# The lead-in of a fused convolution and two-layer MoE kernel: tail taps on TensorE, other work placed elsewhere

### What does this kernel compute?

```python
# attn: softmax over the 7 taps, then a causal convolution, one set of taps per head
w = softmax(weight)                                   # 8 heads x 7 taps
out = np.einsum('hk,bskhg->bshg', w, x_unf)           # x: 4 x 4096 x 192
# layer 1 on 16384 x 192
h = x @ w_in                                          # 192 x 2048
x = (h * np.cos(h)) @ w_out                           # 2048 x 192
# layer 2
h = x @ w_in2
out = (h * np.clip(h + 3.0, 0.0, 6.0) / 6.0) @ w_out2
```

### What was edited?

TensorE convolves all seven tail taps of tiles 0 and 1 (four before, the other three by GpSimd), and the first two main taps of tile 1 in slots 1 and 2. The unread matmuls go, and the upper units left of a slot are issued in the next one. The last main tap of tile 0, its high and its low part are made in two halves, in two banks. ScalarE copies the halos of the first two tiles and makes the first two main taps of tile 2. Weight pieces 4 and 5 change places, pieces 2 and 3 are loaded before the wait for the first transpose, and casts and splits move to other slots.

```diff
-                  Piece(0, IN, W, FF, 3, 0, 5), Piece(0, OUT, 0, QUARTER, 2, 0, 4),
+                  Piece(0, OUT, 0, QUARTER, 2, 0, 4), Piece(0, IN, W, FF, 3, 0, 5),
...
-        HIGH_BY_DVE = {0: {0: 6, 1: 7, 3: 8, 5: 9, 6: 10}, 1: {0: 11, 2: 12, 4: 13, 6: 14}}
+        HIGH_BY_DVE = {0: {0: 6, 1: 7, 3: 8, 5: 9}, 1: {0: 10, 1: 11, 2: 12, 4: 13, 7: 14}}
...
-        PE_TAPS = 4
+        SECOND_BY_PE, THIRD_BY_ACT = 2, {2: 0, 7: 1}
+        HALF = TOK // 2
...
-        CONV_BEFORE = 2
-        CONV_FIRST = [2, 2, 3, 4, 5, 7, 7, 7, 7]
-        CONV_SECOND = [0, 0, 0, 1, 1, 1, 1, 1, 3]
-        CONV_THIRD = [3, 5, 7, 9, 10, 12, 14, 14, 14]
+        CONV_FIRST = [2, 2, 3, 4, 5, 6, 7, 7, 7]
+        CONV_SECOND = [2, 2, 2, 2, 2, 2, 2, 2, 4]
+        CONV_THIRD = [4, 6, 8, 10, 12, 14, 14, 14, 14]
...
-        TWIN_1, TAIL_1, LOW_TAIL_1, HIGH_1, LOW_1 = 1, 2, 2, 4, 5
+        KEEP_1, TWIN_1, TAIL_1, LOW_TAIL_1, HIGH_1, LOW_1 = 0, 1, 2, 2, 5, 6
...
-        LOW_TAIL_AT = {"drained": 5, "handed": 1}
-        SPLIT_DRAINED = 4
+        LOW_TAIL_AT = {"drained": 6, "handed": 1}
+        SPLIT_DRAINED, TAIL_DRAINED, TWIN_DRAINED = 4, 5, 6
...
             sp.dma_start(w_soft[:, :], weight).then_inc(w_loaded, 16)
-            load_main(0, range(1))
...
-            load_main(0, range(1, 2))
-            for n in range(2):
+            load_main(0, range(2))
+            for n in range(4):
                 load_piece(n)
             sp.wait_ge(x_turned, 1)
             load_main(1, range(P // BLK))
-            for n in range(2, LOADED_FIRST):
+            for n in range(4, LOADED_FIRST):
...
-            def unread(rows, bank):
-                pe.matmul(bank[:, :], win_hi[L1][rows, 0:P], win_hi[L1][rows, 0:TOK], start=True, stop=True)
...
+            def convolve_second(t):
+
+                pe.wait_ge(diag_ready, TAPS + t + 1)
+                if t == 0:
+                    pe.wait_ge(x_turned, 2)
+                last = pe.matmul(acc[1][:, :], diagonal_main(t), xT[:, t:t + TOK], start=t == 0,
+                                 stop=t == SECOND_BY_PE - 1)
+                if t == SECOND_BY_PE - 1:
+                    last.then_inc(second_begun, 1)
+
+            def rest_of_upper(i, ph, q):
+
+                if 0 < q <= LAG and i < 4:
+                    first_upper(5 + i, ph, q - 1, ph.base + q - 1)
+                if 0 < q <= SECOND_BY_PE and i == 4:
+                    convolve_second(q - 1)
+
             def alone(ph, q):
 
-                for i in range(14):
+                for i in range(10):
+                    rest_of_upper(i, ph, q)
                     if i < 9:
                         first_lower(i, ph, q, ph.base + q)
-                    else:
-                        unread(LOW, acc_tail[0])
                     if i >= 5:
                         first_upper(i - 5, ph, q, ph.base + q)
-                    elif q > 0:
-                        unread(UP, acc[0])
...
-                for t in range(PE_TAPS):
+                for t in range(TAPS):
...
-                    if ph.setup == 1 and q == SPLIT_DRAINED:
-                        act.wait_ge(acc_read, ph.number)
-                        split_high(L2, L2)
+                    if ph.setup == 1:
+                        if q == SPLIT_DRAINED:
+                            act.wait_ge(acc_read, ph.number)
+                            split_hi(in_f[L2][:, :], L2)
+                        if q == TAIL_DRAINED:
+                            split_tail(in_ftail[L2][:, :], L2)
+                        if q == TWIN_DRAINED:
+                            split_twin(in_ftail[L2][:, :], L2)
+                        if q in THIRD_BY_ACT:
+                            tap_third(THIRD_BY_ACT[q])
...
-            dve.wait_ge(tails_convolved, 1)
-            dve.wait_ge(rest_step, 2 * (TAPS - PE_TAPS) - 1)
-            dve.tensor_tensor(acc_tail[1][:, :], acc_tail[1][:, :], in_f[L2][:, :], ALU.add).then_inc(tails_summed, 1)
-            split_low_main(acc[0][:, :], L2, 0)
-            split_low_tail(acc_tail[1][0:DT, :], L2, 0)
-            keep_halo(0)
-            dve.wait_ge(halo_ready, 4)
+            conv_first_last()
+            split_low_first()
+            dve.wait_ge(halo_ready, 5)
             turn_main(1)
-            keep_halo(1)
-            for t in range(CONV_BEFORE):
-                conv_first(1, t)
...
-            for t in range(PE_TAPS, TAPS):
-                src, scalar = xT_tail[:, t:t + TOK], taps[:, TAIL, t:t + 1]
-                rest, more = in_f[L2][:, :], in_f[L1][:, :]
...
```

More of the change, by code:

```diff
@@ L199, in conv_moe_kernel @@
         diag_ready = sem("diag_ready")
-        rest_step = sem("rest_step")
-        tails_summed = sem("tails_summed")
+        second_begun = sem("second_begun")
+        third_begun = sem("third_begun")
+        first_half = sem("first_half")
+        last_half = sem("last_half")
         tails_convolved = sem("tails_convolved")
@@ L268, in conv_moe_kernel @@
         FIRST_PIECE_OF = {0: {0: 1, 2: 3, 4: 6}, 2: {0: 11, 4: 13}}
-        OUT_PIECES = {0: [5, 7, 8, 9], 2: [14, 15, 16, 17]}
-        HIGH_BY_DVE = {0: {0: 6, 1: 7, 3: 8, 5: 9, 6: 10}, 1: {0: 11, 2: 12, 4: 13, 6: 14}}
+        OUT_PIECES = {0: [4, 7, 8, 9], 2: [14, 15, 16, 17]}
+        HIGH_BY_DVE = {0: {0: 6, 1: 7, 3: 8, 5: 9}, 1: {0: 10, 1: 11, 2: 12, 4: 13, 7: 14}}
         HIGH_IN = {2: {0: 15, 2: 16, 4: 17}}
@@ L273, in conv_moe_kernel @@
         BY_ACT = [n for n in range(len(PIECES)) if n not in BY_DVE]
-        LOW_FIRST = 6
+        LOW_FIRST, LOW_GATE = 6, 5
         LOW_IN = {1: 6, 2: 7, 4: 8, 6: 9, 8: 10, 10: 11, 12: 12, 14: 13, 16: 14, 18: 15, 20: 16, 22: 17}
@@ L304, in diagonal, with first_bank, diagonal_main @@
         def diagonal(t):
-            return oT[:, t * P:(t + 1) * P]
+            return oT[:, t * P:(t + 1) * P] if t < 4 else sum_tail[:, (t - 4) * P:(t - 3) * P]
+        def first_bank(half):
+            return acc[0] if half else acc_tail[0]
+        def diagonal_main(t):
+            return in_f[L2][:, t * P:(t + 1) * P]
         def chunk_of(buf, q, half):
@@ L352, in steps_before @@
                 return TAPS * i
-            return len(STEPS) * (i - 1)
+            return len(STEPS) * (i - 1) - SECOND_BY_PE - (0 if isinstance(i, int) and i == 2 else len(THIRD_BY_ACT))
         def splits_convolved(ph, q):
@@ L475, in source_waits @@
             def source_waits(ph, q):
+                if q == 0 and ph.setup == 0:
+                    return
                 if ph.setup in FIRST_PIECE_OF and q in FIRST_PIECE_OF[ph.setup]:
                     pe.wait_ge(wlo_done, FIRST_PIECE_OF[ph.setup][q] + 1)
-                if q == 0 and ph.setup == 0:
-                    pe.wait_ge(hi_ready[ph.source], 1)
-                elif q == 0:
+                if q == 0:
                     pe.wait_ge(lo_ready[ph.source], 2 * splits_of(ph))
@@ L485, in split_waits @@
             def split_waits(n):
+                if n == 0:
+                    pe.wait_ge(whi_done, 1)
+                    pe.wait_ge(hi_ready[L2], 1)
                 if n == 1:
                     pe.wait_ge(lo_ready[L2], 1)
+                if n == 2:
+                    pe.wait_ge(wlo_done, 1)
                 if n == 3:
+                    pe.wait_ge(whi_done, 2)
                     pe.wait_ge(lo_ready[L2], 2)
                 if n == 4:
+                    pe.wait_ge(wlo_done, 2)
                     pe.wait_ge(twin_ready[L2], 1)
@@ L600, in phase @@
                     for i in range(TURNS):
+                        if ph.setup == 0:
+                            rest_of_upper(i, ph, q)
                         lower(i, ph, q, ph.base + q, mix_of(ph, q))
@@ L667, in convolve_tails @@
                 pe.wait_ge(halo_ready, 2)
-                for t in range(PE_TAPS):
+                for t in range(TAPS):
                     pe.wait_ge(diag_ready, t + 1)
                     last = pe.matmul(acc_tail[1][:, :], diagonal(t), xT_tail[:, t:t + TOK], start=t == 0,
-                                     stop=t == PE_TAPS - 1)
+                                     stop=t == TAPS - 1)
                 last.then_inc(tails_convolved, 1)
@@ L749, in weight_high, with keep_main_halo, keep_tail_halos, tap_third @@
                 act.activation(dst, src, ACT.Copy).then_inc(whi_done, 1)
+            def keep_main_halo(i):
+                act.wait_ge(x_turned, i + 1)
+                act.activation(halo_at(halo, i + B), xT[:, TOK:], ACT.Copy).then_inc(halo_ready, 1)
+            def keep_tail_halos():
+                act.wait_ge(x_tail_turned, 2)
+                for i in range(2):
+                    act.activation(halo_at(halo_tail, i + B), xT_tail[i * DT:(i + 1) * DT, TOK:],
+                                   ACT.Copy).then_inc(halo_ready, 1)
+            def tap_third(n):
+                act.wait_ge(halo_ready, 4 * 2 + 2)
+                t, part = STEPS[n]
+                src, dst = (xT, in_f[L1]) if part == MAIN else (xT_tail[0:DT, :], in_ftail[L1])
```

(85 more changed lines are left out.)

### Where does the old version spend its time?

How to read it: one execution, slowest core, us unless ns; L and a number is a source line. 1 busy time by engine, 2 the same in 40 slices (tenths; PEclk the granted TensorE clock), 3 DMA queues, 4 the chain that set the end, 5 groups by cost and what they waited for, 6 DMA issues and landing times.

```text
span 2240.3 us, 56702 instructions
## 1 busy us (share of the span) xinstructions
PE 2225.2 (99%) x19507; PEld 2201.1 (98%) x19507; DVE 1830.3 (82%) x2504; ACT 1729.5 (77%) x2834; POOL 1517.6 (68%) x1072
## 2 busy tenths in 40 slices
PE   8999999999999999999999999999999999999999
PEld 6899999999999999999999999999999999999998
DVE  7978888888888888888888888888888888888854
ACT  6777777887777877778777788777787777877775
POOL 8976676666666666666666666666666666666664
PEclk9999999999999999999999999999999999999999
DMA  4110000000000000000000000000000000000001
GB/s 97 53 20 16 15 0 14 14 14 14 7 7 14 14 14 14 0 14 14 14 14 1 13 14 14 14 8 6 14 14 14 14 0 14 14 14 7 3 6 23
DMA packets 208556, 33.14 MB, mean 15 GB/s; under 512 B 203136, under 2 KB 207232, under 8 KB 208512
## 3 DMA queue, kind: packets, MB, share of 16 engines
q1 hardware_dynamic: 205344, 32.14, 8.1%
q10 hardware_dynamic: 3168, 0.39, 0.1%
HBM read 19.92 MB, written 12.58 MB: 15 GB/s over the span
## 4 chain that ended last, share of the span: by engine, by line
PE 96%; DVE 2%; ACT 1%; POOL 0%; issue 0%; DVEq 0%; ACTq 0%; POOLq 0%
PE h_ps L458 46%; PE acc L465 30%; PE acc_tail L472 20%; DVE gate L850 1%; ACT pre L711 0%; ACT pre L701 0%; ACT g_hi L715 0%; DVE pre L839 0%; DVE wtail_hi L942 0%; POOL in_f L1131 0%; DVE wout L942 0%; DVE acc L927 0%; POOL in_f L1133 0%; PE h_ps L662 0%; DVE win_hi L942 0%
## 5 line engine op out<-in xcount | busy, mean ns | idle before, releaser
L1079 POOL TENSOR_TENSOR g_lo<-gate,g_hi 128x512 fp32r<-128x512 f32 x1024 | 1470.3, 1457 | 707.5 <-ACT g_hi L715 706.8
L465 PE MATMUL acc<-g_hi,wout 64*128 64x512 f32 x4096 | 1416.8, 386 | 0.0
L458 PE MATMUL h_ps<-in_hi,win_hi 64*128 64x512 f32 x2048 | 792.3, 387 | 8.1 <-POOL wtail_lo L1099 5.7
L458 PE MATMUL h_ps<-in_lo,win_hi 64*128 64x512 f32 x2048 | 791.3, 387 | 0.0
L458 PE MATMUL h_ps<-in_hi,win_lo 64*128 64x512 f32 x2048 | 791.3, 387 | 0.0
L472 PE MATMUL acc_tail<-g_lo,wout 64*128 64x512 f32 x2048 | 791.3, 386 | 0.0
L458 PE MATMUL h_ps<-in_tail,wtail_hi 64*128 64x512 f32 x2048 | 790.8, 386 | 0.0
L472 PE MATMUL acc_tail<-g_hi,wout 64*128 64x512 f32 x2048 | 790.8, 386 | 0.0
L465 PE MATMUL acc<-g_lo,wout 64*128 64x512 f32 x2048 | 790.4, 386 | 0.0
L465 PEld LDWEIGHTS acc<-g_hi,wout 64*128 64x128 f32 x4096 | 753.1, 184 | 3.3 <-issue 0.9
L715 ACT ACTIVATE g_hi<-gate 128x512 fp32r<-128x512 f32 x1024 | 623.4, 631 | 113.2 <-DVE gate L853 53.4
(11 more groups left out here) (111 smaller groups left out, 2387.3 us busy)
## 6 DMA issues: line engine op xcount, KB each, us to landing
out_dram<-o_blk SPq DMA_DIRECT2D x128, 64.0 KB, 1.8
x_in<-in_x SPq DMA_DIRECT2D x126, 64.0 KB, 2.2
blk_tail<-in_x SPq DMA_DIRECT2D x62, 64.0 KB, 2.2
out_dram<-blk_tail SPq DMA_DIRECT2D x62, 64.0 KB, 1.8
stage<-in_moe_w_out SPq DMA_DIRECT2D x7, 384.0 KB, 3.3
stage<-in_moe_w_in SPq DMA_DIRECT2D x3, 512.0 KB, 4.4
stage<-in_moe_w_in SPq DMA_DIRECT2D x6, 256.0 KB, 4.1
pre<-in_moe_w_in SPq DMA_DIRECT2D x2, 256.0 KB, 4.1
```

Of the source, the lines that this page charges most:

```text
L458: return pe.matmul(chunk_of(h_ps, q, half), w, x, start=start, stop=stop)
L465: return pe.matmul(acc[pair][:, :], wout[layer][rows, 2 * q + half, cols], g[rows, :], start=start, stop=stop)
L1079: pool.tensor_tensor(chunk_of(g_lo, q, half), chunk_of(gate, q, half), chunk_of(g_hi, q, half).bitcast(F32), ALU.subtract).then_inc(glo_re ...
```

### How fast was the old version?

| what | value |
|---|---|
| median of three runs | 2241.71 us |
| the profiled execution: its own time, its span | 2241.99 us, 2240.3 us |
| PE matmul, busy | 2225.2 us (99%) |
| PE weight load, busy | 2201.1 us (98%) |
| VectorE (DVE), busy | 1830.3 us (82%) |
| ScalarE (ACT), busy | 1729.5 us (77%) |
| GpSimd (POOL), busy | 1517.6 us (68%) |
| mean granted clock of TensorE | 0.998 |
| share of PE in the chain that ended last | 96% |

### Did it help?

The edit hardly moved the run time (-0.29%).

The changed kernel takes 2235.47 us (median of nine executions, 2235.00 to 2236.28), beside 2241.86 us for the kernel before, measured with it. The ratio is 0.9971, with a 95% interval of 0.9961 to 0.9981: 6.4 us faster. The profiled execution took 2235.08 us over a span of 2233.4 us, 6.9 us less than the span before. It is one of the quicker of the nine, so the spans differ by half a microsecond more than the medians do.

The account below looks back on a forecast made before the run. The prediction took TensorE to bound the kernel, the change acting on the lead-in before it is fed without gaps: 2241.7 - 4.8 (earlier steady work) - 0.1 (work behind) = 2236.8 us, between 2234.6 and 2239.3.

Parts of the forecast that it names:

- GpSimd's taps and the low weight pieces hold the first slot: Lead-in: GpSimd sums three tail taps until 13.8 us, then makes low pieces; changed, pieces ready by 11.3, TensorE's taps end 13.7.
- The first result near 17.0 us, the steady work 4.8 us sooner: First slot: result near 17.0 us instead of 21.5, second half another 0.3 earlier, chain to the 29.05 us gate unchanged.
- The warm clock: First slot: TensorE, at granted clock 0.50 after idling before, is warm after the change; no separate size given.
- I count 0.1 us for all of it: Behind the lead-in: moving a tap, weight casts and splits gains 0.1 us in all, against 2.2 us lost in three gate waits.
- The moved splits and casts shorten one wait and lengthen another: Behind the lead-in: gate waits shorten, but later low splits hold the next phase's first slot nearly as long; within the 0.1 us.
- The other side: no unread matmuls, idle time, a cold clock: First slots: TensorE idles one to two us, then 10 us at half pace; 4.9 gained, 6 lost, 2243 us; slower 0.03.

### Why the prediction came true, and which step of it was off

The main cause is the lead-in. Before the change TensorE stood idle from 11.1 to 16.8 us, because three tail taps on GpSimd kept it from making the low weight pieces, and after that pause it ran at half its clock until about 22.3 us (granted clock 0.50 from 16 to 22 us, 0.92 from 22 to 24). Now TensorE does these taps itself, starts the first slot at 13.76 us at full clock, and the gate that releases the fourth slot comes 4.5 us sooner. With the lead-in changed and all later work in its old places, the kernel took 2236.80 us against 2241.84: about 5.0 of the 6.4 us. The unread matmuls were not taken out by themselves, so what that part of the lead-in is worth is not shown.

- **GpSimd's taps and the low weight pieces hold the first slot.** Right. With the taps on TensorE, the low pieces that the first slot needs were ready at 11.2 us, and TensorE's taps ended at 13.8 us (forecast: 11.3 and 13.7, from 0.43 us per instruction).
- **The first result near 17.0 us, the steady work 4.8 us sooner.** Right in kind, a little too much: the result was read at 17.36 us, and the way from there to the gate became 0.4 us shorter (forecast: 0.3), so the gate came 4.5 us earlier, in a second profile of the same kernel 3.8 us. That second profile reached TensorE's full pace 1.5 us later, and the tap matmuls, now on the path, ended later with it. Moving the tail taps alone shortened the span by 2.1 us, VectorE's halo copies and two taps standing in the way, and took 2238.79 us in the median. With the new load order as well it was 4.2 us of span and 2237.82 us. With the rest of the new lead-in (two taps of tile 1 on TensorE, halos on ScalarE, halves of the last tap) it was 4.7 us and 2236.80 us; these parts were not tried one by one.
- **The warm clock.** The prediction used it but gave it no term. Filling only the idle time with unread matmuls, so that nothing is made earlier, took 2238.71 us: 3.1 us of gain, so the clock is a large part of what the lead-in gives. This does not add up with the shares above, since both shorten the same chain. The Trainium skill says, in "TensorE: Matmul & The Clock Gate", section "What's actually happening", that half rate is the default, that activity releases it, and that the moment of release varies from run to run. The traces agree: one kernel, unaltered, reached full pace at 8.9 and at 10.4 us, and its span differed by 0.7 us.
- **"I count 0.1 us for all of it", the work behind the lead-in.** This term failed; it is about 2.4 us (6.9 us between the spans less 4.5 at the gate that releases the fourth slot; 6.2 less 3.8 in the second profile). The larger part, 1.2 to 1.4 us, are the first two convolution steps of the third tile (tap 0 of its main and tap 0 of its tail channels; the section on the change calls them two main taps, which is not exact), which ScalarE now makes. With them back on VectorE the kernel took 2236.76 us against 2235.61 unaltered beside it, and a span of 2235.5 against 2234.1. The prediction did not price that they leave VectorE. From 50 to 90 us VectorE sets the pace through its gates: one tap of 1.48 us, with GpSimd at work beside it, put the next gate 1.4 us further back. The other part, 1.1 us, came without any new place of the later work: with the lead-in changed alone, the lead grew from 3.6 us at that gate to 4.7 us in the span. Two casts of VectorE took 0.55 and 0.56 us there instead of 1.32 and 1.28, and the lead grew by 0.3 us behind the first and by 0.7 us behind the second; where only the idle time was filled they took 1.34 and 1.27 us in the profiled execution, and the lead did not grow. In the kernel before, the first cast began at 30.91 us inside a subtraction of GpSimd (30.52 to 31.81) and ended behind it; the short one began before GpSimd's subtraction, which took 1.55 us instead of 1.29. So the earlier start seems to have changed also which of the two engines waits for the other. That the casts are the reason fits these traces, but was not tried by itself.
- **The moved splits and casts shorten one wait and lengthen another.** Right, as far as tried. Before, TensorE waited 2.2 us for gates from 30 to 130 us; in the changed kernel it waited 1.5 us there for low splits. With splits, casts and the third tile's taps put back the kernel took 2236.80 us, with those taps alone put back 2236.76 us: with the taps on VectorE, placing splits and casts in other slots gave nothing that can be measured. Whether ScalarE could make the taps without those new places was not tried.
- **The other side: no unread matmuls, idle time, a cold clock.** It did not happen. The first slots' own units, some without a partner in the other row half, and the two main taps of tile 1 kept TensorE busy for all of 16 to 24 us, and the clock stayed at 1.00. A wait can cost the clock here, however: in the kernel with only the tail taps moved TensorE waited 1.90 us for a gate and the granted clock was 0.57 from 26 to 30 us, with the unread matmuls still in.

So the time fell inside the range, 1.3 us below its centre, partly by luck, as two misses went against each other: the start was overrated by 0.3 to 1.0 us, and the work behind it underrated by some 2.3 us.

### What carries over to other kernels?

A wait early in a kernel costs its length and, when TensorE has been idle in it, the half clock behind it; here moving small work onto the idle TensorE paid on both counts, but its pace in the first ten microseconds then set the start. When work is moved, price also what leaves the engine that makes the gates: placing splits and casts in other slots gave nothing by itself here, moving the third tile's first steps off VectorE gave over one microsecond. Look also at what GpSimd does beside VectorE: the same cast took 0.55 or 1.32 us. Count matmuls per stretch, not busy time, when two row halves overlap.

### What did the runs show of the hardware?

- The pace before full speed is not in the granted-clock column of these profiles: it reads 1.00 from 4 to 8 us, while the tap matmuls' weight loads come every 0.85 us, and every 0.43 us later. The changed kernel, columns PE, PEld, DVE, ACT, POOL, clock, DMA:

```profile
4.00:8.00 4.00, 3.87 (x12) 2.26 (x11) 2.70 (x7) 3.27 (x10) 0.00 (x0) 1.00 0.95 218
```

- A copy of six columns on VectorE took 0.15 to 0.17 us or, beside GpSimd's subtractions, 0.5 to 2.0 us. The Trainium skill, "SBUF — State Buffer", section "Who interferes with whom", says that copies in a two-port mode and GpSimd exclude each other for a whole instruction. The trace agrees: with only the tail taps moved, the copy that began at 17.62 us ended at 19.63, near the end of GpSimd's subtraction (19.58). On ScalarE such copies took 0.19 to 0.21 us.
- The clock fell to half after a pause of 1.90 us with thin activity around it (0.76 and 1.34 us of work in two stretches of 2 us), while pauses of 0.97 us (in the kernel before) and 1.53 us (in the changed kernel with the third tile's taps back on VectorE; 0.47 us of work from 84 to 86 us, full work before and behind) left it at 1.00. The lines of those two pauses:

```profile
48.98 0.50 PE L458 MATMUL h_ps<-in_hi,win_hi 64*128 64x512 f32 x1 [0.97 <-DVE gate L850]
85.92 0.47 PE L467 MATMUL h_ps<-in_hi,win_hi 64*128 64x512 f32 x1 [1.53 <-DVE in_tail L1051]
```
